# Swapping the widths of the first and the last tile, and a third PSUM place in the drain of a two-layer feed-forward

**Profile.** How to read it: one execution, slowest core, us unless ns; L and a number is a source line. 1 busy time by engine, 2 the same in 40 slices (tenths; PEclk the granted TensorE clock), 3 DMA queues, 4 the chain that set the end, 5 groups by cost and what they waited for, 6 DMA issues and landing times.

```text
span 1418.1 us, 19798 instructions
## 1 busy us (share of the span) xinstructions
PE 1405.2 (99%) x6810; PEld 1196.3 (84%) x6810; DVE 1104.5 (78%) x1350; ACT 1124.0 (79%) x1507; POOL 70.2 (5%) x61
## 2 busy tenths in 40 slices
PE   8999999999999999999999999999999999999997
PEld 8998888898888888888888888888888888888886
DVE  5876666556877887788788888888887888888887
ACT  3676677546877887788788888888888888888886
POOL 4510011211000000000000000000000000000000
PEclk9999999999999999999999999999999999999999
DMA  8545878542011011100000000000000000000000
GB/s 256 177 146 167 290 235 278 162 148 69 0 30 31 1 31 31 31 9 8 1 8 7 7 7 0 7 7 7 7 0 7 7 7 7 0 7 7 8 8 12
DMA packets 46900, 79.21 MB, mean 56 GB/s; under 512 B 4707, under 2 KB 26441, under 8 KB 46073
## 3 DMA queue, kind: packets, MB, share of 16 engines
q1 hardware_dynamic: 44505, 68.43, 15.6%
q10 hardware_dynamic: 2208, 9.99, 2.0%
q0 software_dynamic: 128, 0.02, 0.0%
HBM read 59.12 MB, written 19.23 MB: 55 GB/s over the span
## 4 chain that ended last, share of the span: by engine, by line
PE 94%; DVE 3%; ACT 1%; issue 1%; DMA 0%; ACTq 0%; DVEq 0%
PE ps L169 12%; PE ps L184 12%; PE ps L171 12%; PE ps L170 12%; PE ps L186 12%; PE ps L185 12%; PE ps L703 6%; PE ps L669 5%; PE ps L780 3%; PE ps L684 3%; PE ps L692 3%; PE ps L677 1%; PE ps L652 1%; DVE stage L371 1%; DVE g_lo L384 1%
## 5 line engine op out<-in xcount | busy, mean ns | idle before, releaser
L384 DVE TENSOR_TENSOR g_lo<-stage,g_hi 128x1024 fp32r<-128x1024 f32 (+2 forms) x199 | 238.7, 1200 | 169.1 <-ACT g_hi L289 169.0
L184 PE MATMUL ps<-g_hi,w_hi 128*128 128x512 f32 (+2 forms) x800 | 309.7, 387 | 5.9 <-DVE g_lo L384 4.7
L169 PE MATMUL ps<-x_hi,w_hi 128*128 128x512 f32 (+2 forms) x800 | 310.6, 388 | 0.1
L171 PE MATMUL ps<-x_lo,w_hi 128*128 128x512 f32 (+2 forms) x800 | 307.4, 384 | 0.0
L186 PE MATMUL ps<-g_lo,w_hi 128*128 128x512 f32 (+2 forms) x800 | 307.2, 384 | 0.0
L170 PE MATMUL ps<-x_hi,w_lo 128*128 128x512 f32 (+2 forms) x800 | 307.2, 384 | 0.0
L185 PE MATMUL ps<-g_hi,w_lo 128*128 128x512 f32 (+2 forms) x800 | 307.2, 384 | 0.0
L298 ACT ACTIVATE relu<-ps 128x1024 f32<-128x1024 f32 (+2 forms) x200 | 201.7, 1008 | 108.8 <-PE ps L171 106.0
L371 DVE SCALAR_TENSOR_TENSOR stage<-stage,alpha_sb 128x512 f32<-128x512 f32 (+2 forms) x400 | 276.5, 733 | 3.7 <-ACT stage L329 3.6
L329 ACT ACTIVATE stage<-ps,sign_sb 128x512 f32<-128x512 f32 (+2 forms) x400 | 251.2, 673 | 3.5 <-PE ps L171 2.0
L415 DVE TENSOR_TENSOR g_lo<-g,g_hi 128x1024 fp32r<-128x1024 f32 (+2 forms) x200 | 239.7, 1198 | 14.0 <-ACT g_hi L317 13.7
(11 more groups left out here) (59 smaller groups left out, 1169.8 us busy)
## 6 DMA issues: line engine op xcount, KB each, us to landing
work<-dft_back SPq DMA_DIRECT2D x49, 256.0 KB, 3.1
g_dram<-work SPq DMA_DIRECT2D x49, 256.0 KB, 3.7
gt<-g_dram SPq DMA_DIRECT2D x12, 784.0 KB
gt<-x_seq SPq DMA_DIRECT2D x32, 196.0 KB
work<-v_seq SPq DMA_DIRECT2D x32, 196.0 KB
work<-dft_forward SPq DMA_DIRECT2D x49, 128.0 KB, 3.4
x<-x_gate ACTq DMA_DIRECT2D x4, 1560.0 KB, 8.0
out_t<-x SPq DMA_DIRECT2D x23, 256.0 KB, 2.0
```

Of the source, the lines that this page charges most:

```text
L169: nc.tensor.matmul(into[:, c, :t], w_hi[k][:, at], x_hi[layer][:, :t], start=True, stop=False)
L171: last = nc.tensor.matmul(into[:, c, :t], w_hi[k][:, at], x_lo[layer][:, :t], start=False, stop=True)
L184: nc.tensor.matmul(acc[layer][:, :t], w_hi[k][:, at], hi[:, c], start=first, stop=False)
L384: nc.vector.tensor_tensor(g_lo[1][:, at, :, :t], g2[at][:, :, :t], g_hi[1][:, at, :, :t].bitcast(FP32), ALU.subtract).then_inc(g2_lo_ready, 1)
```

**Starting point.**

| what | value |
|---|---|
| median of 3 runs | 1419.36 us (1418.54 to 1419.79) |
| the profiled execution: its own time, its span | 1420.0 us, 1418.1 us |
| TensorE (PE) busy | 1405.2 us, 99% |
| ScalarE (ACT) busy | 1124.0 us, 79% |
| VectorE (DVE) busy | 1104.5 us, 78% |
| share of TensorE in the chain that ended last | 94% |
| relu of 128x1024 on ScalarE (L298), mean | 1008 ns |
| rounding of 128x1024 on ScalarE (L289) | 1026 ns |
| signed copy of 128x512 on ScalarE (L329) | 673 ns |
| low part of 128x1024 on VectorE (L384) | 1200 ns |
| activation of 128x512 on VectorE (L371) | 733 ns |

**Task.**

```python
def reference(x, v, pos_emb, w1, w2, moe_*, moe2_*):
    y = long_convolution(x * v, relu(pos_emb @ w1) @ w2 * window)   # by FFT, over 12480 rows
    t = x * y                                                       # (12480, 128)
    g = np.maximum(t @ moe_w_in, 0.0) ** 2                          # layer 1: 128 -> 2048
    t = g @ moe_w_out                                               #          2048 -> 128
    h = t @ moe2_w_in                                               # layer 2: 128 -> 2048
    g = np.maximum(h, 0.0) + moe2_alpha * np.minimum(h, 0.0)
    return g @ moe2_w_out                                           #          2048 -> 128
```

**Change tried.** The first tile gets 256 columns and the last 448. In the drain, layer 2's inner values rotate through three PSUM places (the third is the two banks that the convolution's sums used), the signed copy has two SBUF places, and the first products run three pairs ahead of the second. The signed copy of a pair waits for the activation of the pair before the last one instead of the last one, everywhere in layer 2. In the last round the store copy of a finished tile comes one step later on ScalarE.

```diff
-T, EDGE = 512, (448, 256)
+T, EDGE = 512, (256, 448)
...
-    signed_h2, g2_even, g2_odd = (mem["w_raw"][k][:, at:at + 2 * T].rearrange("p (c t) -> p c t", c=2)
-                                  for k, at in ((2, 0), (2, 2 * T), (0, 0)))
-    g2 = [g2_even, g2_odd]
+    signed_h2, g2 = ([mem["w_raw"][k][:, at:at + 2 * T].rearrange("p (c t) -> p c t", c=2) for k in (2, 0)]
+                     for at in (0, 2 * T))
...
-    h = [ps[:, 2 * k:2 * k + 2, :] for k in range(2)]
+    h = [ps[:, 2 * k:2 * k + 2, :] for k in (0, 1, 3)]
...
-        return h[0] if in_drain(l2) and l2 % 2 else h[1]
+        return h[(0, 2, 1)[(l2 - DRAIN) % 3]] if in_drain(l2) else h[1]
...
-            for k in range(PAIRS + 1):
+            for k in range(PAIRS + 2):
                 if k < PAIRS:
-                    pe.wait_ge(signed_h2_ready, 2 * (last + k - 1))
+                    pe.wait_ge(signed_h2_ready, 2 * (last + k - 2))
                     first_product(1, k, width(NT - 1), h2_of(last + k), h2_ready).then_inc(h2_ready, 1)
-                if k == 0:
+                if k == 1:
                     second(last - 1)
-                if k == 2:
+                if k == 3:
                     pe.wait_ge(out_ready, NT - 1)
-                if 2 <= k <= PAIRS:
-                    second(last + k - 2)
+                if k >= 3:
+                    second(last + k - 3)
...
-                    if s == 4 and (not isinstance(i, int) or i >= 2):
+                    if s == (6 if isinstance(i, int) and i == NT else 4) and (not isinstance(i, int) or i >= 2):
...
-                        wait(act, g2_ready, 2 * l2)
+                        wait(act, g2_ready, 2 * (l2 - 1))
...
-                            nc.scalar.activation(signed_h2[:, c, :t], h2_of(l2)[:, c, :t], ACT.Copy,
-                                                 scale=sign_sb[:, at:at + 1]).then_inc(signed_h2_ready, 1)
+                            nc.scalar.activation(signed_h2[(s - 3) // 2 % 2][:, c, :t], h2_of(l2)[:, c, :t],
+                                                 ACT.Copy, scale=sign_sb[:, at:at + 1]).then_inc(signed_h2_ready, 1)
...
+            signed = signed_h2[pair % 2]
...
-                nc.vector.scalar_tensor_tensor(out=g2[pair % 2][:, c, :t], in0=signed_h2[:, c, :t],
-                                               scalar=alpha_sb[:, at:at + 1], in1=signed_h2[:, c, :t],
+                nc.vector.scalar_tensor_tensor(out=g2[pair % 2][:, c, :t], in0=signed[:, c, :t],
+                                               scalar=alpha_sb[:, at:at + 1], in1=signed[:, c, :t],
```

**Outcome.** About level: a run takes 0.18% less time than it did.

The kernel takes 1416.65 us (median of 20 runs, 1415.82 to 1418.16) against 1419.38 us for the kernel before (median of 20 runs). The ratio is 0.9982, 95% interval 0.9975 to 0.9988: 2.7 us faster, a little under 0.2%. The profiled execution took 1416.62 us, its span is 1414.8 us.

What follows compares the result with a forecast made beforehand. TensorE was taken to bound the kernel nearly everywhere, waiting in the drain for VectorE's low parts. The sum was 1419.4 - 5.2 (end) + 1.8 (start) = 1416.0 us, 8 in 10 between 1413.8 and 1418.8.

Steps and rivals of the forecast that it cites:

- the terms of the end: End of the kernel: drain gains 4.9 us, last mixed round 0.6, wider last copy and store minus 0.3; 5.2 us in all.
- TensorE's idle time in the drain: Drain, from 1391.15 us to the last product's end: about 6.7 us idle, some 1.8 us left after, gain 4.9 us.
- The last mixed round: The last mixed round, at the end: it loses its short waits too, a gain of 0.6 us.
- the wider end: End of the kernel: the last copy and store are wider, a cost of 0.3 us.
- the start would lose 1.8 us: Round 1, layer 2 at 256 columns: TensorE's four products fall to about 4.2 us, ScalarE needs some 3.9; 1.8 us lost.
- The fill of round 1: Start of round 1: the fill has 0.5 us less work to cover its first chain, part of the 1.8 us loss.
- round 0: Start: round 0 stays with TensorE, as its waits are short beside a 3.2 us step.
- 96 matmuls shrink by 0.08 at the start: Both ends: 96 matmuls shrink by 0.08 us at the start and grow by it at the end, some 8 us each way.
- the single signed copy makes the drain serial: Drain: the single signed copy and the two places make VectorE's chain serial; VectorE is busy 10.28 of 12 us.
- The strongest way to the other side: Rounds 1 and 0: layer 1's chain outlasts 8 pairs' steps, sums meet loads; 6 us back, 1420.5 us; slower had 0.09.
- sums of round 0 that meet their loads: Round 0, at the start: the sums meet their loads, part of the 6 us back in the counter-case.

**Why the prediction was right, and where its terms were off.**

The main cause: the whole gain comes from the drain's order, in which TensorE issues first products three pairs ahead, with a third PSUM place, and ScalarE's copy of the finished tile 23 stands behind the rounding of the last tile's first pair instead of before it. With these drain parts alone and the old widths the kernel took 1416.51 us, as the full change (1416.65); with two places and two ahead put back, and the copy at its old step, it took 1419.40, the time of before (1419.38). The two act together: with three ahead and the copy early it took 1418.12 us beside 1419.67 for the kernel before, and with two ahead and the copy late 1419.27. The wait that both must clear is one of 1.35 to 1.55 us at the entry to the wide drain; ScalarE works through its program in order, and a copy or a signed copy that waits for TensorE holds back the rounding that TensorE itself needs next. With 448 columns in the last tile that is most of it (the old order is slower behind the entry too, 2.7 us a pair against 2.48, but the new one gives about as much back in two waits at the end): from the last sum of the convolution to the end the full change takes 742.2 us, with the copy early 743.5, with two ahead 744.2 wherever the copy stands. (The intervals of 0.9992 and 0.9982 overlap; it is these lengths and the waits that tell the two apart.) With 256 columns the drain parts saved 2.8 us over the same stretch: of two waits at the entry, 1.03 and 1.31 us, the first fell to 0.30 and the second went. Which part does it there was not measured, and the third place was never run without the products three ahead.

The Trainium skill says this of the engines in "TensorE: Matmul & The Clock Gate", section "Architectural detail: the array is 16× 32×32, not 1× 128×128": "ACT/DVE are strict FIFO". The traces agree: with the copy early the rounding started at 1393.66 us, 2.63 us after VectorE's activation had given it its input (about 1391.03), behind a copy that had waited 1.94 us.

Point by point:

- The time. Forecast was 1416.0 us, from 1413.8 to 1418.8; measured 1416.65. The direction held, the gain was 2.7 us where 3.4 was forecast. It stayed within 0.2%, which had been given 0.37, where more than 0.2% had 0.54. The closeness owes something to luck: the terms of the end missed both ways, as below.
- That TensorE's idle time in the drain was some 6.7 us and would fall to 1.8 us: it fell to 3.5 us by the same count, a gain of 3.2 us and not 4.9. The last mixed round, forecast with 0.6 us, gained 1.8 us by difference, and the wider end, from the last matmul's start to the end of the span, cost 0.5 us (2.8 to 3.3 us) and not 0.3. Together the end gained 4.5 us where 5.2 was forecast. One of the waits left, 0.99 us before the second product of the last pair but one, is new: that pair's rounding waits 1.53 us for TensorE to free its place, and its low part comes late by it. With the products two ahead the waits there are 0.25 us or less, which fits; but no run changed that wait alone.
- That the start would lose 1.8 us, because the narrower layer 2 of round 1 covers less: it lost 2.2 us, but only in part at the places named. The fill of round 1 lost nothing (two waits of 0.40 and 0.59 us where before it had one of 0.95), and round 0 nothing either. The pairs of round 1 lost 0.7 us, in gaps of about 0.1 us in which a second product starts late. The other 1.5 us are where round 2 begins, with waits of 0.31 and 0.66 us for the low parts of the next tile's inputs.
- "96 matmuls shrink by 0.08 at the start": wrong, a tile has 96 for each layer, 192 in all, and 16.1 us move each way, not 8. It did no harm, since the same number stood on both sides.
- That the single signed copy makes the drain serial, beside the two places: wrong for the copy, at least with three places and 448 columns. With one signed copy the change took 1416.87 us, the same as with two (1416.65).
- The sum read the change as one piece: the drain's gain was reckoned with wide tiles, and the swap's cost at the start taken from it. The runs showed that the widths are worth nothing that can be measured: alone 1419.05 us beside 1419.28, since 2.5 us gained at the end pay for 2.4 us lost at the start, and next to the new drain 1416.65 beside 1416.51 us. I had a reason for each side, and no row was asked which of the parts could be left out.
- The later place of ScalarE's copy and the products three ahead did not appear in the prediction at all, though both are in the diff; it reckoned the drain by busy time and by how many places there are, not by what ScalarE has to do first. Without the later place the change keeps only about half of its gain, 1.3 us less; with two ahead that place is worth nothing.
- The strongest way to the other side, layer 1's chain outlasting round 1's shorter step by 0.5 us in each of 8 pairs, did not come at that size: in the timeline three pairs of the eight are longer, by 0.07 to 0.14 us (second products of layer 1 start at 340.39, 344.75, 349.06 and 353.44 us, 4.31 to 4.38 us apart, where undisturbed pairs are 4.24 apart). Its other half, sums of round 0 that meet their loads, came in one place with a wait of 0.16 us. Its time does not add up either: 1419.4 - 5.2 + 6 is 1420.2 us, not 1420.5, and 6 us on top of the forecast would be 1422.0.

**What to carry to other kernels.**

Where an engine runs a fixed program, look at what stands ahead of the instruction that the bottleneck waits for, not only at that instruction's own inputs: a store copy one step too early cost 1.3 us here. Moving that copy was worth nothing while the products ran two ahead; the third place with the products three ahead was worth 0.8 us without the move, and the two together 2.1 us. Running one product further ahead pays when it lets the follower's next input arrive before the wait that now precedes it; a second buffer pays only where its wait exceeds the engine's slack (0.87 us once and 0.3 to 0.4 us in each pair here, which ScalarE had to spare). Moving work from one end of a kernel to the other fills holes at one end and opens them at the other: reckon both before taking it as a gain.

**What was unexpected of the hardware.**

TensorE's busy time hides short waits. In the stretch of round 1 from 344 to 352 us the table of stretches says busy 8.00 of 8.00, but the starts in the timeline say otherwise:

```profile
344.75 0.50 PE L184 MATMUL ps<-g_hi,w_hi 128*128 128x512 f32 x1
345.56 0.39 PE L184 MATMUL ps<-g_hi,w_hi 128*128 128x512 f32 x1
```

Three matmuls of 512 columns took 0.81 us from start to start, where in the drain of the kernel before the same three took 0.69; the duration of 0.50 instead of 0.39 gives it away. The first three behind a wait that the profile does show, at 1391.15 us in the kernel before, have the same mark: a duration of 0.50, and 0.80 us to the next three. So TensorE had stopped before 344.75, and behind a stop the first matmul takes some 0.11 us more. A matmul's end in the profile lies behind the next one's start (0.39 long, 0.23 apart), so a stop shorter than that overlap, 0.16 us, leaves no idle time, and a longer one shows that much less. So a bracket of TensorE stands for about 0.27 us more than it says, which is most of the difference between the 2.0 us of brackets in the drain after and the 3.5 us by count. For such waits compare start with start.

In the steady rounds matmuls of 512 columns start 0.227 us apart (three of them from 700.18 to 700.86 us in the timeline of the kernel after) with the granted clock at 1.00, its 2.4 GHz level. The Trainium skill has, in "TensorE: Matmul & The Clock Gate", section "Wait — 56ns, not 53.3ns?", 215.7 ns for 512 columns back to back at that level. These fp32r matmuls, each with weights of its own, are 5% slower than that, and the measurement decides; no run here says why.
